# Expert units of 480 rows in place of 512 in a routed two-layer MoE

### What does this kernel compute?

```python
def _moe2_ref(x, expert_emb, tau, w1, w2):   # x: 3072 x 384, w1: 8 x 384 x 1024, w2: 8 x 1024 x 384
    ...
    logits = xn @ en.T / tau
    expert_idx = np.argmax(logits, axis=1)
    ...
    gate_w = probs[np.arange(N), expert_idx]
    for e in range(E):
        mask = expert_idx == e
        if not mask.any():
            continue
        h = np.maximum(x[mask] @ w1[e], 0.0)
        out[mask] = gate_w[mask, None] * (h @ w2[e])
    return out
```

### Which lines change?

A block becomes 120 rows, a tile 240 and a unit 480. Slots are numbered by blocks of 120 in the tables; the most units that can be needed goes from 13 to 15 (kept odd), and the list of token numbers from 68 to 72 columns. The gather and the transposes keep 128 rows, of which 120 are used.

```diff
-ROWS = 2 * P
+RB = 120
+ROWS = 2 * RB
 UNIT = 2 * ROWS
-NUNIT = NTOK // UNIT + NE - 1
+NUNIT = (NTOK + NE * (UNIT - 1)) // UNIT
+NUNIT += 1 - NUNIT % 2
...
-NSUB = NREG * UNIT // P
+NSUB = NREG * UNIT // RB
...
-                                then(w.tensor_scalar(quot, slot, 1.0 / P, -(P - 1) / (2 * P), ALU.mult, ALU.add))
+                                then(w.tensor_scalar(quot, slot, 1.0 / RB, -(RB - 1) / (2 * RB), ALU.mult, ALU.add))
                                 then(w.tensor_scalar(quot, quot, ROUND, -ROUND, ALU.add, ALU.add))
-                                then(w.scalar_tensor_tensor(out=rem, in0=quot, scalar=-float(P), in1=slot, op0=ALU.mult, op1=ALU.add))
+                                then(w.scalar_tensor_tensor(out=rem, in0=quot, scalar=-float(RB), in1=slot, op0=ALU.mult, op1=ALU.add))
...
-                            g.indirect_dma_start(out, bass.IndirectOffsetOnAxis(ap=index_out[u][:, s_:s_ + 1].bitcast(U32), axis=0),
-                                                 yb[u][:, s_, :], None, bounds_check=NTOK - 1, oob_is_err=False
+                            g.indirect_dma_start(out, bass.IndirectOffsetOnAxis(ap=index_out[u][0:RB, s_:s_ + 1].bitcast(U32), axis=0),
+                                                 yb[u][0:RB, s_, :], None, bounds_check=NTOK - 1, oob_is_err=False
...
-                            rows = slice(s_ * P, (s_ + 1) * P)
+                            rows = slice(s_ * RB, (s_ + 1) * RB)
...
-                                m.matmul(pO2[s_][:, 0:HD], h_hi[:, f, rows], hi, start=(f == 0), stop=False)
-                                m.matmul(pO2[s_][:, 0:HD], h_hi[:, f, rows], lo, start=False, stop=False)
-                                ins = m.matmul(pO2[s_][:, 0:HD], h_lo[:, f, rows], hi, start=False, stop=(f == NF2 - 1))
+                                m.matmul(pO2[s_][0:RB, 0:HD], h_hi[:, f, rows], hi, start=(f == 0), stop=False)
+                                m.matmul(pO2[s_][0:RB, 0:HD], h_hi[:, f, rows], lo, start=False, stop=False)
+                                ins = m.matmul(pO2[s_][0:RB, 0:HD], h_lo[:, f, rows], hi, start=False, stop=(f == NF2 - 1))
...
-                            s.activation(x_hi[:, :, s_ * P:(s_ + 1) * P], pX2[s_][:, 0:HD].rearrange("p (k r) -> p k r", k=KC),
+                            s.activation(x_hi[:, :, s_ * RB:(s_ + 1) * RB], pX2[s_][:, 0:HD].rearrange("p (k r) -> p k r", k=KC)[:, :, 0:RB],
...
-                    assert link(w.tensor_scalar(column_i[:, :], column[:, :], float(NREG - 1), float(UNIT // P), ALU.min, ALU.mult)) == n_expert
+                    assert link(w.tensor_scalar(column_i[:, :], column[:, :], float(NREG - 1), float(UNIT // RB), ALU.min, ALU.mult)) == n_expert
...
-                            w.tensor_scalar(yb[u][:, s_, :], pO2[s_][:, 0:HD], own_gate[u][:, s_:s_ + 1], None, ALU.mult
+                            w.tensor_scalar(yb[u][0:RB, s_, :], pO2[s_][0:RB, 0:HD], own_gate[u][0:RB, s_:s_ + 1], None, ALU.mult
```

More of the change, by code:

```diff
@@ L1559, in _ @@
                     link(w.tensor_reduce(slot[:, :], rank[:, :, :], AX.X, ALU.add))
-                    link(w.tensor_scalar(quot[:, :], slot[:, :], 1.0 / P, -(P - 1) / (2 * P), ALU.mult, ALU.add))
+                    link(w.tensor_scalar(quot[:, :], slot[:, :], 1.0 / RB, -(RB - 1) / (2 * RB), ALU.mult, ALU.add))
                     link(w.tensor_scalar(quot[:, :], quot[:, :], ROUND, -ROUND, ALU.add, ALU.add))
-                    link(w.scalar_tensor_tensor(out=rem[:, :], in0=quot[:, :], scalar=-float(P), in1=slot[:, :],
+                    link(w.scalar_tensor_tensor(out=rem[:, :], in0=quot[:, :], scalar=-float(RB), in1=slot[:, :],
                                                 op0=ALU.mult, op1=ALU.add))
@@ L1604, in rows_lo @@
                             dve.wait_ge(sm["x_hi_ready"], t * 2 + s_ + 1)
-                            part = slice(s_ * P, (s_ + 1) * P)
-                            w.tensor_tensor(x_lo[:, :, part], pX2[s_][:, 0:HD].rearrange("p (k r) -> p k r", k=KC),
+                            part = slice(s_ * RB, (s_ + 1) * RB)
+                            w.tensor_tensor(x_lo[:, :, part], pX2[s_][:, 0:HD].rearrange("p (k r) -> p k r", k=KC)[:, :, 0:RB],
                                             x_hi[:, :, part].bitcast(F32), ALU.subtract).then_inc(sm["x_lo_ready"], 1)
```

### Where does the old version spend its time?

The page is one execution under the profiler, slowest core; times in us unless marked ns, Lnnn a source line. Parts: engine busy times, 40 slices in busy tenths (PEclk is TensorE's granted clock), DMA queues, the critical chain, the costliest instruction groups (busy, mean ns, idle before and its releaser), DMA issues. The chain is left out here.

```text
span 1209.3 us, 45366 instructions
## 1 busy us (share of the span) xinstructions
PE 1128.0 (93%) x19443; PEld 982.0 (81%) x19443; DVE 807.5 (67%) x1615; ACT 628.3 (52%) x1388; POOL 348.4 (29%) x338
## 2 busy tenths in 40 slices
PE   1768899999999999999999999999989999999996
PEld 0446779788896979798797979797868999999996
DVE  5796967777876778786786868554376545554553
ACT  4757365574646475665647474543343433443342
POOL 7140342331506152332407051300002222222222
PEclk9989999999999999999999999999999999999998
DMA  8222421130303021120303020000307443233411
GB/s 170 64 71 42 107 48 36 22 61 4 81 4 74 9 49 36 35 49 3 81 4 81 4 48 10 22 9 10 112 16 256 147 142 116 91 132 134 140 40 32
DMA packets 157138, 78.30 MB, mean 65 GB/s; under 512 B 131019, under 2 KB 144875, under 8 KB 156960
## 3 DMA queue, kind: packets, MB, share of 16 engines
q1 hardware_dynamic: 148560, 59.04, 19.2%
q0 software_dynamic: 4384, 11.88, 3.3%
q10 hardware_dynamic: 4016, 4.73, 1.2%
HBM read 66.15 MB, written 11.06 MB: 64 GB/s over the span
## 5 line engine op out<-in xcount | busy, mean ns | idle before, releaser
L1182 PE MATMUL pO<-wo_sb,hid 128*128 128x384 f32 x576 | 205.4, 495 | 0.2 <-ACT x L973 0.2
L968 ACT ACTIVATE silu<-pGV 128x256 f32<-128x256 f32 x144 | 55.0, 383 | 203.9 <-PE pGV L1168 203.1
L1182 PEld LDWEIGHTS pO<-wo_sb,hid 128*128 128x128 f32 x576 | 102.5, 190 | 55.7 <-ACT x L973 0.3
L1166 PE MATMUL pGV<-xT_hi,wg_hi 128*128 128x256 f32 x432 | 134.2, 311 | 1.4 <-issue 1.4
L1516 ACT ACTIVATE h_hi<-pH 128x256 fp32r<-128x256 f32 x128 | 49.1, 384 | 165.0 <-PE pH L1461 165.0
L749 DVE TENSOR_TENSOR hid<-silu,pGV 128x256 f32<-128x256 f32 x144 | 59.3, 414 | 99.8 <-ACT silu L968 99.5
L524 POOL TENSOR_TENSOR qcs<-qin,kin 128x384 f32<-128x384 f32 x24 | 24.9, 1038 | 350.4 <-issue 330.0
L1167 PE MATMUL pGV<-xT_lo,wg_hi 128*128 128x256 f32 x432 | 121.9, 282 | 0.1
L1168 PE MATMUL pGV<-xT_hi,wg_lo 128*128 128x256 f32 x432 | 121.9, 282 | 0.0
L1167 PE MATMUL pGV<-xT_lo,wv_hi 128*128 128x256 f32 x432 | 121.8, 282 | 0.0
L1166 PE MATMUL pGV<-xT_hi,wv_hi 128*128 128x256 f32 x432 | 121.7, 282 | 0.0
(11 more groups left out here) (306 smaller groups left out, 3134.8 us busy)
## 6 DMA issues: line engine op xcount, KB each, us to landing
raw<-in_moe_w SPq DMA_DIRECT2D x20, 768.0 KB, 8.5
w_sb<-in_moe_w SPq DMA_DIRECT2D x16, 768.0 KB, 7.6
re<-in_a_re SPq DMA_DIRECT2D x24, 192.0 KB, 3.1
im<-in_a_im SPq DMA_DIRECT2D x24, 192.0 KB, 3.5
qin<-in_q SPq DMA_DIRECT2D x24, 192.0 KB, 3.0
kin<-in_k SPq DMA_DIRECT2D x24, 192.0 KB, 3.9
vin<-in_v SPq DMA_DIRECT2D x24, 192.0 KB, 4.1
routed_rows<-x ACTq DMA_DIRECT2D x24, 192.0 KB, 2.3
```

The lines of the kernel that those rows point to most:

```text
L968: s.activation(act_g[f % 2], pGV[f % 2][:, 0:TOKS], ACT.Silu).then_inc(sm["act_ready"], 1)
L1166: mm.matmul(to, hi, x_hi[:, kk, :], start=(kk == 0), stop=False)
L1182: ins = mm.matmul(pO[:, 0:HD], hid[:, f, s_ * P:(s_ + 1) * P], wo_sb[:, f, :], start=(f == 0), stop=(f == NF - 1))
```

### How fast was the old version?

| | before |
|---|---|
| median of 3 runs | 1221.9 us |
| lowest, highest | 1211.11, 1222.6 us |
| profiled execution | 1211.38 us, span 1209.3 us |
| mean granted clock | 0.984 |
| PE busy | 1128.0 us (93%) |
| PE weight load busy | 982.0 us (81%) |
| DVE busy | 807.5 us (67%) |
| ACT busy | 628.3 us (52%) |
| POOL busy | 348.4 us (29%) |
| DMA | 78.30 MB, mean 65 GB/s |

### What happened to the run time?

The kernel needs nearly the same time, 0.49% less.

| | before | after |
|---|---|---|
| median | 1217.25 us (20 runs) | 1211.62 us (20 runs) |
| lowest, highest | 1211.11, 1222.6 us | 1205.46, 1216.3 us |
| profiled execution | 1211.38 us, span 1209.3 us | 1210.51 us, span 1208.2 us |
| mean granted clock, profiled | 0.984 | 0.979 |
| PE busy | 1128.0 us | 1124.7 us |

The ratio is 0.9951, 95% interval 0.9936 to 0.9967: 0.5% faster, 5.6 us by the medians. Before's median went from 1221.9 us of three runs to 1217.25 us of twenty, within its spread.

The account below looks back on a forecast made before the run. TensorE alone was taken to bound the expert stage, the only part affected. From the median of 1221.9 us, 7.9 us saved on 1152 first-layer matmuls gave 1214 us, range 1203 to 1250.

Parts of the forecast that it names:

- TensorE alone sets the time of the expert stage: Expert stage: TensorE is busy 282.44 of 282.50 us at granted clock 1.00, so no other engine sets the time.
- ScalarE's and VectorE's shorter instructions: Expert stage: ScalarE needs 113 us and VectorE 149 us, so their shorter instructions lie off the path.
- second layer's weights of 120 columns: Second expert layer: only the stationary side is cut, to 120; its 384 moving columns stay, so no saving was counted.
- The price per column: First expert layer: 0.43 ns a column, so 16 columns save 6.9 ns on each of 1152 matmuls, 7.9 us.
- a change within 1%: Whole kernel: time within 1% of before, chance 0.53, against 0.16 for faster and 0.31 for slower.
- The wider tables: Tables of 72 columns for 68 and 15 unit numbers for 13: small DVE work, under 0.3 us.
- The floor: First-layer matmuls: something, perhaps the weight load, has a floor near 110 ns; at 120 ns nothing would be saved.
- The ninth unit: Expert stage: an expert with 481 to 512 rows adds a unit of 34.3 us, giving 1248 us; chance 0.3.
- estimate from the traffic: Second unit before: 4.69 MB moved, less weights and gathered rows, leaves 0.75 MB, 465 to 500 scattered rows.

### Why the prediction held, and where it was loose

**Main cause.** The kernel became 0.5% faster (1217.25 to 1211.62 us, ratio 0.9951, 0.9936 to 0.9967; timed again 0.9926, 0.9903 to 0.9949) because the first expert layer's 1152 matmuls stream 240 rows for 256. The expert stage fell from 282.48 to 274.32 us. With only these matmuls put back to 256 rows and all else of the change kept, the stage was 283.21 us and the ratio to the kernel before 1.000 (0.9981 to 1.002). Their pace went from 119.3 to 112.2 ns each, from start to start.

**What bounds the stage.** The prediction said that TensorE alone sets the time of the expert stage. It holds: 282.44 of 282.48 us busy before, 274.31 of 274.32 after. ScalarE's and VectorE's shorter instructions gave nothing: they are in the kernel with 256 rows put back, whose stage is no shorter than before. Neither did the second layer's weights of 120 columns, whose load fell from 188 to 182 ns under matmuls that stream 384 columns at 176.5 ns each before and after.

**The size.** The prediction counted 0.43 ns a column, taken between matmuls of 256 and 384 columns, and 7.9 us. Measured: 8.2 us in the stage, 7.1 ns a matmul for the 6.9 predicted. The price per column was a little low because it came from shares of the chain of waits, which give the six transposes 0.66 us a tile where the starts in the timeline leave them 0.57, and so leave the second layer too little. The same starts give 119.3 ns at 256 columns and 176.5 at 384, 0.45 ns a column and 8.2 us. Against the kernel with only these matmuls put back, the saving is 8.9 us. The 0.7 us between that kernel's stage and the one before lie mostly in the first layer (8.63 us a tile for 8.59); why it is slower there was not isolated.

**The predicted time.** It was 1214 us, with a change within 1% held likeliest at 0.53, and came out at 1211.62 us. The gap is mostly the start: the sum was taken from a median of three runs, 1221.9 us, which twenty runs put at 1217.25 us; from there it would have said 1209.4 us. The sum put nothing behind the stage, and there lies a small cost. In the five profiles with the new bound of 15 units and eight in use, 8.0 us pass between the last scatter's instruction and the end of the span, against 7.3 us in the one profile before, with a bound of 13. That engines skip two more unit numbers is one reading; it was not tried alone, and with nine units in use of 15 the tail was 5.1 us (1239.3 - 1234.23), so its length isn't simply the number skipped. The cause stays open. Net, the traces give 8.2 us less 0.9 us from the end of the stage to the end of the span, 7.3 us or a ratio of 0.994, inside both measured intervals. The wider tables, priced at under 0.3 us, cost nothing that shows: the routing, from the norms to the first expert matmul, takes 60.06 us before and 59.8 to 60.5 us in six profiles with wider tables.

**The floor.** The prediction warned that something other than columns, perhaps the weight load, holds matmuls near 110 ns, and that 113 ns would stay just above. The floor is real and the change ended just above it, at 112.2 ns, as forecast. With 192 moving rows in eight of nine first-layer matmuls the stage fell by only 0.9 us more (273.45 us), a pace of 111.4 ns where 0.45 ns a column would give about 91. With blocks of 116 rows a tile took 17.12 us, the same as with 120. When seven of nine matmuls at 192 rows also got weights of 64 columns for 128, they ran at 90.7 ns and the stage was 254.89 us. So the floor goes with the 128 stationary columns. That it is the time of their load is the reading that fits: the profile's load row falls from 192 to 135 ns with 64 columns, 0.89 ns a column, an estimate of 114 ns for 128. Those matmuls also wrote half the output partitions, which was not taken apart. With 0.45 ns a column below 119.3 ns at 256, an estimate puts the crossing at about 240 moving rows. This is close to the Trainium skill, "TensorE: Matmul & The Clock Gate", section "LDWEIGHTS (loading the stationary operand)", which puts a load at the number of stationary columns over 1.2 in ns: an estimate from that page of 107 ns for 128 columns, where the runs here show 111.4 ns. The same page, section "Back-to-back issue gap", says that the spacing of matmuls in such a stream is set by both the load and the matmul, as the pair of runs shows.

**The ninth unit.** The prediction gave 0.3 to an expert with 481 to 512 rows. It did not happen: 16 tiles after, as before. With units of 464 rows a ninth unit appeared (2268 matmuls for 2016), so the fullest expert lies between 465 and 480 rows. The prediction's estimate from the traffic, 465 to 500 rows, holds at its low end. Its own terms give 0.75 MB, or 488 rows, and the rounding of 133 GB/s alone only 477 to 500; the low end needs the allowance for fetched instructions that the prediction names without a size. That every expert fitted in 480 rows, with at most 15 to spare, was in part luck. The kernel with units of 464 rows took 1241.45 us in its one run, and its stage 34.2 us more, for the 34.3 us that the prediction had priced.

**Why two single profiles mislead here.** The two profiled spans differ by 1.1 us where the stage differs by 8.2. The first expert matmul came at 917.02 us in one and 923.22 us in the other, and 5.75 of these 6.2 us were there at the norms (856.96 and 862.71 us), ahead of every changed instruction. From 75 to 100 us the granted clock was 0.91 in one and 0.77 in the other, around 775 us 1.00 and 0.97. The timed runs of each kernel spread by 11 us, more than the whole effect, and the runs with a lower mean clock are mostly the slower ones (0.971 at 1215.08 us, 0.981 at 1207.72 us).

### What carries over to other kernels?

To cut padding, look first at whether the operand that shrinks is the moving or the stationary one, and what the matmul's pace is against the time to load its weights. Here the moving side paid 7.1 ns for 16 columns down to 240, and 0.85 ns for the next 48, because with 128 stationary columns of 32-bit type no pace below 111 ns was reached. Padding that is cut by a fixed tile size also sets a cliff: 480 slots a unit gained 0.5%, 464 cost a ninth unit of 34.2 us, so such a size belongs to the data that it was chosen on. And where the part ahead of the change has a clock that varies, compare the changed stage by itself, and check with a mark ahead of it that the lag was there before.

### What did the runs show of the hardware?

- A stream of matmuls with a new 128x128 weight of 32-bit type before each runs at 111.4 ns with 192 moving rows and 112.2 ns with 240, 119.3 to 119.8 ns with 256 and 176.5 ns with 384, at granted clock 1.00. The pace behaves as the larger of two times, not their sum, though the profile gives each load 182 to 192 ns.
- The load's time in the profile goes with the stationary columns: 188 to 192 ns for 128, 182 for 120, 178 for 116, 135 for 64; with 64 the pace at 192 moving rows fell to 90.7 ns.
- At a granted clock of 1.00 the stage repeats to 0.01 us between two profiles of the same kernel (274.32 us twice), while the whole kernel's time varies by 11 us.
